# Top-k attention and two feed-forward networks: the second network's product by ScalarE and GpSimd, loads and pieces placed anew

**Profile.** The page is one execution under the profiler, slowest core; times in us unless marked ns, Lnnn a source line. Parts: engine busy times, 40 slices in busy tenths (PEclk is TensorE's granted clock), DMA queues, the critical chain, the costliest instruction groups (busy, mean ns, idle before and its releaser), DMA issues.

```text
span 1067.4 us, 21906 instructions
## 1 busy us (share of the span) xinstructions
PE 952.6 (89%) x7672; PEld 650.8 (61%) x7676; DVE 876.0 (82%) x1972; ACT 714.4 (67%) x1462; POOL 589.8 (55%) x826
## 2 busy tenths in 40 slices
PE   4668878787668999999899989999999999999998
PEld 1223345454445666776667767676677667787776
DVE  5688899999989999998999999989999999331020
ACT  3587776796877677777776678768876687442122
POOL 1354377777798555655775556546765566422111
PEclk9888988999889999999999999999999999999999
DMA  9963589977455654785467557763666357623364
GB/s 318 325 176 69 123 232 300 279 180 173 101 159 131 155 125 107 202 183 114 96 145 172 105 107 185 194 132 86 148 146 149 86 116 143 136 77 86 90 176 135
DMA packets 252174, 164.50 MB, mean 154 GB/s; under 512 B 196000, under 2 KB 208288, under 8 KB 251552
## 3 DMA queue, kind: packets, MB, share of 16 engines
q1 hardware_dynamic: 252064, 163.10, 62.5%
HBM read 102.76 MB, written 13.11 MB: 109 GB/s over the span
## 4 chain that ended last, share of the span: by engine, by line
PE 53%; DVE 14%; ACT 10%; issue 9%; POOL 8%; DMA 5%; SPq 1%; POOLq 0%; ACTq 0%; DVEq 0%
PE ff_ps L737 42%; PE x_T_ps L691 4%; PE scores_ps L672 4%; DVE search L1097 2%; DVE top L1094 2%; DVE search L1103 2%; DVE top L1086 2%; DMA w_T<-w_T_in 2%; DMA probs_T<-prob_rows 2%; POOL g_low L1378 1%; ACT prob_rows L890 1%; ACT scores L862 1%; DMA piece<-w 1%; POOL prob_rows L1356 1%; POOL scores L1354 1%
## 5 line engine op out<-in xcount | busy, mean ns | idle before, releaser
L737 PE MATMUL ff_ps<-x_high,w_ring 128*128 128x288 f16 x1024 | 199.0, 286 | 1.5 <-ACT x_out L917 1.1
L1356 POOL TENSOR_TENSOR prob_rows<-scores,prob_rows 128x576 f16<-128x576 f32 x144 | 184.8, 1283 | 12.0
L890 ACT ACTIVATE prob_rows<-scores,inverse_total 128x576 f16<-128x576 f32 x144 | 111.0, 771 | 58.3 <-DVE inverse_total L1114 47.6
L842 ACT ACTIVATE scores<-scores_ps 128x576 f32<-128x576 f32 x144 | 92.4, 642 | 81.0 <-POOL prob_rows L1356 54.5
L737 PE MATMUL ff_ps<-x_low,w_ring 128*128 128x288 f16 x512 | 146.4, 286 | 0.0
L737 PE MATMUL ff_ps<-x_T_high,w_in_high 128*128 128x288 f16 x448 | 131.5, 294 | 15.1 <-DVE gate L1127 10.9
L672 PE MATMUL scores_ps<-keys,queries 64*64 64x288 f32 (+1 forms) x1280 | 107.0, 442 | 38.5 <-ACT scores L842 29.9
L737 PE MATMUL ff_ps<-x_T_low,w_in_high 128*128 128x288 f16 x448 | 131.2, 293 | 0.0
L737 PE MATMUL ff_ps<-x_T_high,w_in_low 128*128 128x288 f16 x448 | 131.2, 293 | 0.0
L737 PE MATMUL ff_ps<-g_high,w_out_high 128*128 128x288 f16 x448 | 128.5, 287 | 0.0
L1378 POOL TENSOR_TENSOR ab_low<-gate,ab_high 128x288 f16<-128x288 f32 x64 | 46.9, 734 | 147.2 <-ACT ab_high L957 147.1
(11 more groups left out here) (120 smaller groups left out, 2176.7 us busy)
## 6 DMA issues: line engine op xcount, KB each, us to landing
w_ring<-second_weights SPq DMA_DIRECT2D x192, 256.0 KB, 3.0
queries<-q_T SPq DMA_DIRECT2D x32, 288.0 KB, 4.4
keys<-k_T SPq DMA_DIRECT2D x8, 576.0 KB, 6.4
out<-y_out SPq DMA_DIRECT2D x32, 144.0 KB, 2.4
w_T<-w_T_in SPq DMA_DIRECT2D x2, 2048.0 KB, 17.2
v_rows<-v_rows_in SPq DMA_DIRECT2D x4, 1024.0 KB, 6.7
w_in_whole<-w_in SPq DMA_DIRECT2D x4, 1024.0 KB, 16.4
piece<-w SPq DMA_DIRECT2D x8, 512.0 KB, 5.4
```

What stands on the lines that cost most here:

```text
L737: last = nc.tensor.matmul(out, stationary[i], moving[j], start=first and n == 0, stop=last_one and n == 2)
L842: act.activation(sc[:, t.ring(RING), :].rearrange("p (a b) -> p a b", a=2), ps[:, :, 0:HALF], ACT.Copy).then_inc(s_copied, 1)
L890: act.activation(rows[:, rows_place(t), 0, 0:S], sc[:, t.ring(RING), :], ACT.Copy, scale=rinv[:, r:r + 1]).then_inc(prob_high, 1)
L1356: pool.tensor_tensor(rows[:, rows_place(t), 1, 0:S], row, rows[:, rows_place(t), 0, 0:S], ALU.subtract).then_inc(prob_low, 1)
```

**Timings so far.**

- time, median of 3 runs: 1067.27 us (1065.55 to 1071.16)
- the profiled execution: its time, its span: 1069.15 us, 1067.4 us
- TensorE busy (matmuls): 952.6 us, 89%
- VectorE busy: 876.0 us, 82%
- ScalarE busy: 714.4 us, 67%
- GpSimd busy: 589.8 us, 55%
- DMA: 164.50 MB, mean 154 GB/s

**Task.**

```python
scores = scale * np.matmul(q, k.transpose(0, 1, 3, 2))
kth = np.partition(scores, -top_k, axis=-1)[..., -top_k:-top_k + 1]      # top_k = 32
scores = np.where(scores >= kth, scores, -1000000000.0)
scores = scores - np.max(scores, axis=-1, keepdims=True)
attn = np.exp(scores)
attn = attn / (np.sum(attn, axis=-1, keepdims=True) + 1e-09)
x = np.matmul(attn, v)                         # then 2304 x 512
h = x @ w_in                                   # 512 x 2048
x = (h * (1.0 / (1.0 + np.exp(-1.702 * h)))) @ w_out
a = x @ w1                                     # 512 x 1024
b = x @ w2
out = (a * b @ w3) @ w_out2                    # w3 1024 x 1024, w_out2 1024 x 512
```

**Patch.**

- The second network's product a*b: before, ScalarE copies a out of PSUM and VectorE multiplies b (in PSUM) with it. After, ScalarE copies b as well (which frees b's bank), GpSimd multiplies the two in SBUF one slot later, and ScalarE's high part and GpSimd's low part follow in the slot after that.
- The low part of x2 (input of the second network) is made by GpSimd in two instructions instead of by VectorE in one.
- Pieces: of the 12 stored ones VectorE does no part now; ScalarE scales half, GpSimd the other half, and GpSimd subtracts. Of the other 16 VectorE keeps its quarter and ScalarE takes half of the scaling of the rest.
- The scaling of v for its low part moves from ScalarE to GpSimd.
- Loads of whole weights are issued by ScalarE's queue instead of SyncE's, at slots spread out; the first two wait for the first q and k, and the second q and k wait for two tiles' scores. w_in comes in two transfers instead of four. The product of w3 and the last weight begins two slots later.
- After the last a and b units one slot is left empty; VectorE's order of the reciprocal and two search passes is swapped.

The declarations of semaphores are left out.

```diff
-PRODUCTS_IN_SLOT = {2: 2, 3: 2, 4: 2, 5: 2, 6: 2, 7: 2, 8: 1, 9: 2, 11: 2, 12: 2, 13: 1, 14: 2, 15: 1, 16: 2, 17: 2,
-                    18: 1, 19: 2, 20: 2}
+PRODUCTS_IN_SLOT = {4: 2, 5: 2, 6: 2, 7: 2, 8: 2, 9: 2, 10: 2, 11: 2, 12: 1, 13: 2, 14: 2, 15: 2, 16: 2, 17: 1, 18: 2,
+                    19: 2, 20: 2}
 PRODUCT_SLOTS = [slot for slot, n in PRODUCTS_IN_SLOT.items() for _ in range(n)]
...
 PRODUCT_COPIES = {PRODUCT_SLOTS[4 * i + 3] + 1: i for i in range(WBLK)}
-W_IN_LOADS = {3: 0, 4: 1, 5: 2, 6: 3}
+W_IN_LOADS = {5: 0, 6: 1}
 W2_LOADS = {9: 0, 10: 1}
...
                  if u.exists()]
-        first = 3 * (slot - TAIL_SLOT)
-        return units[first:first + 3] if first >= 0 else []
+        first, last_of_ab = 3 * (slot - TAIL_SLOT), 2 * KD + 2 * WBLK
+        if first < last_of_ab:
+            return units[first:first + 3] if first >= 0 else []
+        return units[first - 3:first] if first > last_of_ab else []
     if period < 0:
...
         return {"in": (gate_done, NU * c + i + 1), "a": (a_copied, WBLK * c + i + 1),
-                "b": (ab_made, WBLK * c + i + 1), "out": (x2_copied, KD * c + i + 1),
+                "b": (b_copied, WBLK * c + i + 1), "out": (x2_copied, KD * c + i + 1),
                 "y": (y_copied, KD * c + i + 1)}[kind]
...
-    def early(a, i):
-        if i < STORED:
-            return a[:, :, 0, :]
-        return a[:, 0:PIECE // KD]
-    def late(a, i):
-        if i < STORED:
-            return a[:, :, 1:KD, :]
-        return a[:, PIECE // KD:PIECE]
+    def lowered_by_vector(a):
+        return a[:, 0:PIECE // 4]
+    def scaled_by_scalar(a, i):
+        return a[:, :, 0:KD // 2, :] if i < STORED else a[:, PIECE // 4:5 * PIECE // 8]
+    def scaled_by_gpsimd(a, i):
+        return a[:, :, KD // 2:KD, :] if i < STORED else a[:, 5 * PIECE // 8:PIECE]
+    def lowered_by_gpsimd(a, i):
+        return [a[:, u, :, :] for u in range(2)] if i < STORED else [a[:, PIECE // 4:PIECE]]
...
                 sp.dma_start(w3o_d[:, i, :], w3s[:, i % 2, :]).then_inc(w3o_stored[i % 2], 16)
-            def load_w_in(k):
-                sp.dma_start(w_in_whole[:, k, :], w_in_d[k * P:(k + 1) * P, :]).then_inc(w_in_loaded, 16)
-            def load_w3(half):
-                cols = slice(half * FF2 // 2, (half + 1) * FF2 // 2)
-                sp.dma_start(w3t[:, :, cols], w3t_d.rearrange("(j p) i -> p j i", p=P)[:, :, cols]).then_inc(w3_loaded[half], 16)
-            def see_second(n, first, last):
-                if n == 1:
-                    sp.wait_ge(magnitudes_set, 2)
-                sp.dma_start(weight2[:, first:last, :],
-                             (w1_d, w2_d)[n][first * P:last * P, :].rearrange("(k p) n -> p k n", p=P)).then_inc(w1_seen, 16)
...
                 load_k(0, 0)
-                sp.dma_start(wo2[:, :, :], wo2_d.rearrange("(j p) n -> p j n", p=P)).then_inc(w3_loaded[0], 16)
-                load_w3(0)
                 sp.wait_ge(zeros_set, 2)
                 load_v(0)
-                load_w3(1)
+                sp.wait_ge(s_copied, 2)
                 load_q(0, 1)
                 load_k(0, 1)
-                see_second(0, 0, KD)
...
                         load_ahead(u)
-                if slot in W_IN_LOADS:
-                    load_w_in(W_IN_LOADS[slot])
-                if slot in W2_LOADS:
-                    half = W2_LOADS[slot]
-                    see_second(1, 2 * half, 2 * half + 2)
                 if slot in SPLIT_SLOTS:
...
                         pe.wait_ge(xt_low, PAIRS)
-                        pe.wait_ge(w_in_loaded, 16 * KD)
+                        pe.wait_ge(w_in_loaded, 32)
                         pe.wait_ge(columns_read, 8)
...
+            def load_w_in(half):
+                act.dma_start(w_in_whole[:, 2 * half:2 * half + 2, :],
+                              w_in_d[2 * half * P:2 * (half + 1) * P, :].rearrange("(k p) n -> p k n", p=P)
+                              ).then_inc(w_in_loaded, 16)
+            def load_w3(half):
+                cols = slice(half * FF2 // 2, (half + 1) * FF2 // 2)
+                act.dma_start(w3t[:, :, cols], w3t_d.rearrange("(j p) i -> p j i", p=P)[:, :, cols]).then_inc(w3_loaded[half], 16)
+            def see_second(n, first, last):
+                if n == 1:
+                    act.wait_ge(magnitudes_set, 2)
+                act.dma_start(weight2[:, first:last, :],
+                             (w1_d, w2_d)[n][first * P:last * P, :].rearrange("(k p) n -> p k n", p=P)).then_inc(w1_seen, 16)
+            def begin_loads():
+                act.wait_ge(q_loaded[0], 32)
+                act.wait_ge(k_loaded[0], 16)
+                act.dma_start(wo2[:, :, :], wo2_d.rearrange("(j p) n -> p j n", p=P)).then_inc(w3_loaded[0], 16)
+                load_w3(0)
+            def load(slot):
+                if slot == 2:
+                    load_w3(1)
+                if slot == 3:
+                    see_second(0, 0, KD)
+                if slot in W_IN_LOADS:
+                    load_w_in(W_IN_LOADS[slot])
+                if slot in W2_LOADS:
+                    half = W2_LOADS[slot]
+                    see_second(1, 2 * half, 2 * half + 2)
             def copy_scores(t):
...
-                if not u.completes or u.kind == "b":
+                if not u.completes:
                     return
...
                                    ).then_inc(y_copied, 1)
+                elif u.kind == "b":
+                    act.wait_ge(second_done, SECOND * u.c + u.number + 1)
+                    act.activation(gf[:, u.ring, :], src, ACT.Copy, scale=AB_SCALE).then_inc(b_copied, 1)
                 else:
...
                 act.activation(piece_place(i, 0), piece_source(i), ACT.Copy, scale=piece_scale(i)).then_inc(piece_high, 1)
+                act.wait_ge(piece_high, i + 1)
+                part = scaled_by_scalar(piece_source(i), i)
+                act.activation(part, part, ACT.Copy, scale=piece_scale(i)).then_inc(piece_scaled[0], 1)
...
                 act.activation(vs[0][:, :, cols], vn[:, :, cols], ACT.Copy, scale=by).then_inc(v_high, 1)
-                act.activation(vn[:, :, cols], vn[:, :, cols], ACT.Copy, scale=by).then_inc(v_high, 1)
...
                 if 2 <= i < 6:
-                    act.wait_ge(w_in_loaded, 16 * KD)
+                    act.wait_ge(w_in_loaded, 32)
                     src = w_in_whole[:, :, 512 * (i - 2):512 * (i - 1)]
...
                 set_threshold(Tile(slot - 2))
+                for u in units_in(slot - 2):
+                    if u.kind == "b":
+                        high_gate(u)
                 for u in before[-1:]:
...
                 for u in before[:-1]:
-                    high_gate(u)
+                    if u.kind == "in":
+                        high_gate(u)
                 ready = weighed_in(slot)
...
                 for u in before[-1:]:
-                    high_gate(u)
+                    if u.kind == "in":
+                        high_gate(u)
                 for u in units[:-1][1:]:
...
                     set_magnitudes(MAGNITUDE_SLOTS[slot])
+                load(slot)
                 if slot in PRODUCT_COPIES:
...
             act.wait_ge(zeros_set, 2)
+            begin_loads()
             for slot in all_slots():
...
                                                    ALU.add, ALU.mult).then_inc(gate_done, 1)
-                elif u.kind == "b":
-                    dve.wait_ge(a_copied, WBLK * u.c + u.i + 1)
-                    dve.wait_ge(second_done, SECOND * u.c + u.number + 1)
-                    nc.vector.scalar_tensor_tensor(gf[:, spot, :], mp[u.bank][:, 0:CHUNK], AB_SCALE, th[:, spot, :],
-                                                   ALU.mult, ALU.mult).then_inc(ab_made, 1)
...
-            def low_x2(c):
-                dve.wait_ge(x2_high, c + 1)
-                nc.vector.scalar_tensor_tensor(x2p[1][:, :, :], x2s[:, :, :], x2_scale[:, 0:1], x2p[0][:, :, :],
-                                               ALU.mult, ALU.subtract).then_inc(x2_low, 1)
             def low_piece(i):
+                if i < STORED:
+                    return
                 dve.wait_ge(piece_high, i + 1)
-                nc.vector.scalar_tensor_tensor(early(piece_place(i, 1), i), early(piece_source(i), i), piece_scale(i),
-                                               early(piece_place(i, 0), i), ALU.mult, ALU.subtract
-                                               ).then_inc(piece_low[i % 2], 1)
+                nc.vector.scalar_tensor_tensor(lowered_by_vector(piece_place(i, 1)), lowered_by_vector(piece_source(i)),
+                                               piece_scale(i), lowered_by_vector(piece_place(i, 0)), ALU.mult,
+                                               ALU.subtract).then_inc(piece_low[i % 2], 1)
...
                 units, before = units_in(slot), units_in(slot - 1)
-                peak_for, scale_for, low_for = (period_at(slot, i) for i in (X2_SPREAD - 1, X2_SPREAD, X2_SPREAD + 2))
```

(51 more changed lines are left out.)

**Estimate beforehand.** TensorE, nearly full, was taken to bound the steady part, latencies and transfers the time before 330 us. 1067.3 - 7 (steady) - 7 (pieces) - 7 (loads) + 1 (end) = about 1047 us, 8 times in 10 between 1027 and 1066.

**After the run.** Slower: a run takes 2.1% more time than it did.

The changed kernel is slower: 1089.56 us median of 4 runs (1087.1 to 1093.08) against 1066.41 us (the kernel before with a fourth run of it); the ratio is 1.021, 95% interval 1.017 to 1.026. Put on a chip once more among the experiments it took 1092.84 us, ratio 1.0214 (1.0189 to 1.0239). The profiled execution has a span of 1088.6 us against 1067.4 us, so there are 21.2 us to find.

What follows compares the result with a forecast made beforehand.

Steps and rivals of the forecast that it cites:

- Both engines have that room: From 400 to 500 us: ScalarE (26 us free) can take 64 copies, GpSimd (42 us free) 80 us of work, 10 per chunk.
- The steady part gives 7 us: Between 420 and 900 us: VectorE sheds about 25 us, TensorE waits only 10.2 us for it, so 7 us are gained.
- The tail costs 1 us: At the end: the longer way from the second branch to its low part costs about 1 us, a guess.
- The spaced loads give 7 us: Spaced loads leave room for the first transposes of the probabilities; of ScalarE's 9.8 us wait for one, 7 us are gained.
- The pieces give 7 us: In the first 330 us: VectorE sheds 13.2 us of low parts of twelve stored pieces, of which 7 us are gained.
- The named way to the other side: New steps hold up the softmax, 14 us over 144 slots; 1075 us with early gain missing; slower by over 0.5%: 0.08.

**Why the prediction was wrong.**

The forecast was 1047 us, faster; measured were 1089.56 us, 2.1% slower. The main cause of the loss: the change gives GpSimd the low part of x2 (3.6 us) and the scaling of v (with its subtraction 4.0 us) in the same slot, three times in the kernel, and the next softmax tile must wait until GpSimd is through. The gaps between tiles grew there from 8.8, 6.6 and 6.6 us to 14.1, 11.6 and 11.6 us, 15.3 us in all. With these two moves alone in the old kernel the same gaps came (13.9, 12.0 and 11.7 us) and the time rose by 1.6% (1085.91 us), and with one partner of the collision moved out of the slot the changed kernel took 1079 to 1081 us instead of about 1090 us. The second largest loss is the tail after the last tile's search, 6.4 us.

- **"Both engines have that room" (42 us free of 100 on GpSimd).** This step failed. The amount was right for what was counted: 79.7 us for the multiplications and x2, where the forecast had 80. But it left out the scaling of v (8 times 1.3 us), one of the two partners in the collision, and the free time was an average over some 17 slots. The work comes in lumps of 7.5 us into slots of about 5 to 7 us, in an engine with a fixed order whose next instruction, a 0.3 us threshold, is awaited by ScalarE. I never laid the work out over the slots. A last kernel, with the product on GpSimd for all chunks but the last, x2 two slots later and v's scaling left on ScalarE, had as much work on GpSimd between 400 and 500 us and took 1062.3 us, 0.6% less than the old one.
- **The steady part gives 7 us, since TensorE waits 10.2 us for VectorE.** Not borne out for the product a*b, which is the larger part of it (28.7 us of VectorE's time): alone it gained 1.2 us from the slot of the first product to the last tile. The slots in which VectorE was the last to finish shrink from 5.24 to 4.88 us, but others get longer (7.8 to 9.0 us at tile 76, 5.8 to 7.1 us at tile 91). Moving x2's low part off VectorE shortens the slot in which VectorE did it from 8.6 to 6.8 us, where the old order of VectorE was kept; in the changed kernel it takes 8.1 us.
- **The tail costs 1 us.** It cost 6.4 us (159.6 to 166.0 us after the start of the last search; in kernels with the same work in the tail it was 164.7 to 166.3 us). With the product alone it was 3.1 us, with x2 and v alone 3.8 us. TensorE waits 2.7 us for GpSimd's low part of x2 and 2.1 us for that of the product, where it waited 0.3 and 0.5 us. VectorE, which made the product and the low part of x2, has nothing else to do there; with both left on it for the last chunk the tail was 159.4 us.
- **The spaced loads give 7 us.** Wrong sign. Alone they cost 0.75% (1075.4 us), a lag of 5.7 us at every later tile. Two slow landings of transposes (12.2 and 15.8 us) came on the chain of work in place of a weight load and one landing (16.6 and 16.4 us). I took the wait of 9.8 us for a thing that spacing removes without asking which transfers would then be under way at that time; that the transposes are slow because of the loads, and that they are the cause of the lag, is read from the chain and was not tested by itself.
- **The pieces give 7 us.** VectorE did lose 13.2 us of work in the early slots, but the early stretch is not bound by VectorE, as the forecast itself said. With the pieces split as before the changed kernel took 1086.76 us, within the noise of the 1090 us, and the tiles in question were no slower.
- **VectorE's swapped order of the reciprocal and two search passes** had no term in the sum. ScalarE waits for the reciprocal, 43 to 49 us in the six profiles with the old order and 66 to 75 us in the twelve with the new one. Where x2's low part and v's scaling were put back on VectorE and ScalarE it costs 13.3 us between tiles 48 and 143 (by elimination: no other difference to the kernel with the product alone acts there), and that explains most of why the changed kernel with both put back, and so without a collision, still took 1089.03 us. In the change as it stands its share is open: no run reverses it alone, and two other arrangements with x2 and v on GpSimd show -0.5 and 3.2 us after tile 48, and 2.7 and 4.1 us between tiles 36 and 42, where the pieces differ too.
- **The named way to the other side, 0.1 us in each of 144 slots from the new steps' fixed order, 1075 us.** The right engines and the right reason, but not the shape: from tile 48 on the other slots moved both ways, by up to 2 us, and gave 2.7 us back in sum, while three in the kernel lost 5 us each. It was given too little weight because it was priced as a drizzle and not by the largest slot.

The parts measured alone add up to 1.6 + 0.75 + 0.1 = 2.4%, against 2.1% measured. That they come so near is not proof that the account is complete: the sum leaves out the pieces and VectorE's order, and the price of the order depends on what it is combined with. What the pieces cost or give is not settled, nor is the 1.8 us that the last kernel loses near tiles 80 and 116.

**What to carry to other kernels.**

Before moving work to an engine with free time, write down what that engine does in each slot of its fixed order and add the lump to the fullest slot it meets: if it then holds longer than the slot lasts, and another engine needs its next instruction, the excess is paid nearly in full (4.9 us more work in the slot, 5.0 us more time), whatever the average says. Measure such kernels by the start of each iteration, since a single gap of 11.6 us among 6 us gaps names its own cause. And treat the last iteration apart: an engine that is busy in the body may be idle in the tail, and moving work there to another engine only makes the way longer. A swap of two steps in an engine's order is a change as well and wants a run of its own: here it had no term in the forecast and no run, and it blurred the runs in which something was put back.

**What was not expected of the hardware.**

- A second input nearly doubled an elementwise job on GpSimd: 1,225 ns to scale 128x1152 in place, 2,378 ns to subtract two inputs of that size, while VectorE did both in one instruction of 1,871 ns from the same buffers. (GpSimd's subtraction also writes f16 where its scaling writes f32.) The Trainium skill, "GPSIMD Engine Reference", section 4.1, gives one-input work as roughly line rate and two-input work as about twice as slow as on VectorE. The trace agrees for the product of 128x288, 795 ns on GpSimd against 448 ns for VectorE (1.8 times, VectorE with one input in PSUM and a scaling besides), but not for the subtraction of 128x1152, 2,378 ns against VectorE's 1,871 ns with the scaling included (1.3 times).
- A stall of a few us is followed by more loss: after TensorE had worked 1.36 us in 6 us its granted clock was 0.50 from 547 to 550 us and 0.79 on average from 550 to 553 us. The kernel before has a clock of 1.00 in the whole stretch from 400 to 900 us.
- The changed kernel repeats its large gaps to 0.1 us between two profiles (11.61 and 11.62 us at tile 80), but not its start: tile 12 began 75.6 to 83.2 us after tile 0 in nine profiles of eight kernels that are the same up to there. An early gain or loss of a few us needs more than one profile.
